# A new opening order: the first weight piece issued by ScalarE, centring in nine parts, and unread products at the start

## What was changed

SyncE's loads are reordered and split (gates, keys and queries, values). The first weight piece and the gain vector are issued on ScalarE's queue behind the first gate. The stages of the opening get another order: the first column stands ahead of the second score, and sums of an item ahead of the next one's score. The centring, three instructions in a row for each of three pieces, becomes nine parts that stand in GpSimd's order behind decays; four of them wait for the keys of an item. A split of a weight in the body becomes two stages, high and low, for two pieces. TensorE begins with 18 matmuls of the averaging matrix with itself, whose result nobody reads.

```diff
+UNREAD = 18
 def opening_stages():
-    out = [("gate", 0), ("gate", 1)] + pre(0) + [("gate", 2), ("score", 0), ("keys", 0)] + pre(1) + [("mask", 0)] + pre(2)
-    out += [("score", 1), ("sums", 0), ("scale", 0), ("keys", 1), ("gate", 3), ("column", 0), ("mask", 1), ("score", 2)]
-    out += [("scale", 1), ("sums", 1), ("centre", 0), ("product", 0), ("keys", 2), ("column", 1)] + pre(3)
-    out += [("mask", 2), ("scale", 2), ("sums", 2), ("score", 3), ("keys", 3), ("high", 0), ("product", 1), ("act high", 0)]
-    out += [("mask", 3), ("sums", 3), ("product", 2), ("act high", 1), ("product", 3), ("low", 0), ("act low", 0)]
-    out += [("act low", 1), ("act", 2), ("gate", 4), ("weight", 1), ("column", 2), ("decay", 4)]
-    return out + [("centre", 1), ("centre", 2)]
+    out = [("gate", 0), ("load", 0), ("gate", 1)] + pre(0) + [("scale", 0), ("gate", 2), ("score", 0), ("keys", 0)]
+    out += pre(1) + [("column", 0), ("mask", 0)] + pre(2) + [("part", 0), ("part", 1), ("part", 2), ("score", 1), ("sums", 0)]
+    out += [("keys", 1), ("mask", 1), ("sums", 1), ("gate", 3), ("score", 2), ("scale", 1), ("keys", 2), ("product", 0)]
+    out += [("high", 0)] + pre(3) + [("mask", 2), ("sums", 2), ("product", 1), ("column", 1), ("part", 3), ("part", 4)]
+    out += [("high", 1), ("score", 3), ("keys", 3), ("mask", 3), ("sums", 3), ("scale", 2), ("product", 2), ("act high", 0)]
+    out += [("act high", 1), ("product", 3), ("low", 0), ("act low", 0), ("act low", 1), ("low", 1), ("act", 2), ("gate", 4)]
+    return out + [("column", 2), ("decay", 4), ("part", 5)]
+PART_AFTER_KEYS = {1: 2, 4: 3, 6: 4, 8: 5}
+PARTS = {("decay", 5): 7, ("keyed", 5): 8}
 def stage_plan():
-    first, then = {0: [("invert", PAIRS)], 1: [("keyed", PAIRS)]}, {}
+    first, then = {0: [("invert", PAIRS)], 1: [("keyed", PAIRS), ("part", 6)]}, {}
...
+            if (what, m) in PARTS:
+                first[at].append(("part", PARTS[what, m]))
...
-    for s, g in ((1, 2), (2, 3), (4, 4), (6, 5)):
-        then.setdefault(s, []).append(("weight", g))
+    for s, what, g in ((1, "high", 2), (2, "weight", 3), (4, "high", 4), (5, "weight", 5)):
+        then.setdefault(s, []).append((what, g))
+    for s, g in ((2, 2), (5, 4)):
+        first[s].append(("low", g))
...
-            load_item(0)
-            for dst, src in ((ident[:, :], identity), (mask[:, :], causal), (rows2[:, :], head_rows), (g_sb[:, :], g_ln)):
-                engine.dma_start(dst, src).then_inc(s_const, 16)
-            load_item(1)
-            load_item(2)
-            load_weight(0, 0)
-            load_item(3)
+            load_gates(0)
+            load_rows(0, ks, k_t)
+            load_gates(1)
+            load_rows(0, qs, q_t)
+            load_const(ident[:, :], identity)
+            load_const(mask[:, :], causal)
+            load_values(0)
+            load_keys(1)
+            load_gates(2)
+            load_values(1)
+            load_keys(2)
+            load_gates(3)
+            load_values(2)
             load_weight(0, 2)
+            load_keys(3)
+            load_values(3)
             load_weight(0, 1)
             load_weight(0, 4)
             load_item(4)
+            load_weight(0, 3)
+            engine.dma_start(rows2[:, :], head_rows).then_inc(s_rows, 16)
             fill_gaps(0)
             load_item(5)
-            load_weight(0, 3)
...
-                    if what == "centre":
-                        centre(0, m)
+                    if what == "part":
+                        if m in PART_AFTER_KEYS:
+                            po.wait_ge(s_kd, PART_AFTER_KEYS[m] + 1)
+                        centre(0, *divmod(m, KD))
...
-            def centre(r, i):
+            def centre(r, i, k):
                 raw = wpiece(2 * i)[3]
                 po.wait_ge(s_mean, r * KD + i + 1)
-                if i and r == 0:
-                    po.wait_ge(s_act, n_in(0, 0))
-                for k in range(KD):
-                    engine.tensor_tensor(raw[:, k, :], raw[:, k, :], w_mean[:, i, :], ALU.subtract).then_inc(s_centred)
+                engine.tensor_tensor(raw[:, k, :], raw[:, k, :], w_mean[:, i, :], ALU.subtract).then_inc(s_centred)
...
+            def load(g):
+                engine.dma_start(wpiece(g)[3], wpiece(g)[0]).then_inc(s_raw[g], 16)
...
+                    if what == "load":
+                        load(m)
+                        engine.dma_start(g_sb[:, :], g_ln).then_inc(s_gain, 16)
...
+            def unread(n):
+                te.wait_ge(s_ones, 4)
+                for _ in range(n):
+                    engine.matmul(hid_banks[1][:, 0:P], mean[:, :], mean[:, :], start=True, stop=True)
...
-                te.wait_ge(s_scaled, KD * (r * KD + i + 1))
...
-                if r == 0 and i == KD - 1:
-                    te.wait_ge(s_k_tok, PAIRS)
+                if r == 0 and i:
+                    te.wait_ge(s_k_tok, BEFORE["column", i]["keys"])
                 for k in range(KD):
+                    te.wait_ge(s_scaled, KD * (r * KD + i) + k + 1)
...
+            unread(UNREAD)
             stages(opening_stages())
             body(0)
```

More of the change, by code:

```diff
@@ L308, in build_program @@
         mix_banks = hid_banks2 + acc
-        s_const = sem("s_const")
+        s_const, s_gain, s_rows = sem("s_const"), sem("s_gain"), sem("s_rows")
         s_f = [sem(f"s_f{i}") for i in range(LR)]
-        s_kqv = [sem(f"s_kqv{i}") for i in range(LR)]
+        s_kq = [sem(f"s_kq{i}") for i in range(LR)]
+        s_v = [sem(f"s_v{i}") for i in range(LR)]
         s_raw = [sem(f"s_raw{g}") for g in range(PIECES)]
@@ L415, in column_bank @@
         def column_bank(r, i):
-            return ring[1] if r == 0 and i == KD - 1 else hid_banks[1]
+            return ring[1] if r == 0 and i else hid_banks[1]
         def y_rows(m):
@@ L447, in load_weight, with load_gates @@
                 engine.dma_start(wpiece(g)[3], wpiece(g)[0]).then_inc(s_raw[g], 16)
-            def load_item(m):
+            def load_gates(m):
                 b, c, chunks, p, i = item(m)
@@ L455, in load_item, with load_rows, load_keys, load_values @@
                 engine.dma_start(fs[:, i, 0:w], f_t[b, p, :, t]).then_inc(s_f[i], 16)
-                engine.dma_start(ks[:, i, 0:w], k_t[b, p, :, t]).then_inc(s_kqv[i], 16)
-                engine.dma_start(qs[:, i, 0:w], q_t[b, p, :, t]).then_inc(s_kqv[i], 16)
-                vd = v_n[b, t, p * PW:(p + 1) * PW].rearrange("(c t) e -> t c e", t=CH)
-                engine.dma_start(vs[:, i, 0:chunks, :], vd).then_inc(s_kqv[i], 16)
+            def load_rows(m, dst, src):
+                b, c, chunks, p, i = item(m)
+                t, w = slice(c * CH, (c + chunks) * CH), chunks * CH
+                engine.dma_start(dst[:, i, 0:w], src[b, p, :, t]).then_inc(s_kq[i], 16)
+            def load_keys(m):
+                load_rows(m, ks, k_t)
+                load_rows(m, qs, q_t)
+            def load_values(m):
+                b, c, chunks, p, i = item(m)
+                t = slice(c * CH, (c + chunks) * CH)
+                vd = v_n[b, t, p * PW:(p + 1) * PW].rearrange("(c t) e -> t c e", t=CH)
+                engine.dma_start(vs[:, i, 0:chunks, :], vd).then_inc(s_v[i], 16)
+            def load_item(m):
+                load_gates(m)
+                load_keys(m)
+                load_values(m)
+            def load_const(dst, src):
+                engine.dma_start(dst, src).then_inc(s_const, 16)
             def fill_gaps(u):
@@ L545, in stages @@
                         po.wait_ge(s_decay, n_scans(m))
-                        po.wait_ge(s_kqv[i], 48 * (m // LR + 1))
+                        po.wait_ge(s_kq[i], 32 * (m // LR + 1))
                         engine.tensor_tensor(part, part, fs[:, i, 0:chunks * CH], ALU.mult).then_inc(s_qd)
-                    if what == "centre":
-                        centre(0, m)
+                    if what == "part":
+                        if m in PART_AFTER_KEYS:
+                            po.wait_ge(s_kd, PART_AFTER_KEYS[m] + 1)
+                        centre(0, *divmod(m, KD))
                     if what == "stats":
                         power(0, m)
-            def centre(r, i):
+            def centre(r, i, k):
                 raw = wpiece(2 * i)[3]
                 po.wait_ge(s_mean, r * KD + i + 1)
-                if i and r == 0:
-                    po.wait_ge(s_act, n_in(0, 0))
-                for k in range(KD):
-                    engine.tensor_tensor(raw[:, k, :], raw[:, k, :], w_mean[:, i, :], ALU.subtract).then_inc(s_centred)
+                engine.tensor_tensor(raw[:, k, :], raw[:, k, :], w_mean[:, i, :], ALU.subtract).then_inc(s_centred)
             def power(r, n):
@@ L589, in _ @@
                 for i in range(KD):
-                    centre(1, i)
+                    for k in range(KD):
+                        centre(1, i, k)
                 block1(1)
@@ L614, in scale @@
                 raw = wpiece(2 * i)[3]
-                ac.wait_ge(s_const, 64)
```

(19 more changed lines are left out.)

## The program it belongs to

```
def _attn_ref(q, k, v, f_logit):                 # q, k, v, f_logit: (4, 8, 768, 48) f32
    f = 1.0 / (1.0 + np.exp(-f_logit))
    for t in range(S):
        state = f[:, :, t, :, None] * state + np.einsum('bhd,bhe->bhde', k[:, :, t], v[:, :, t])
        y[:, :, t] = np.einsum('bhd,bhde->bhe', q[:, :, t], state)

def _moe_ref(x, g_ln, w_ch1, w_ch2):             # x: (4, 768, 384), w_ch1: (384, 1536), w_ch2: (1536, 384)
    xn = (x - mean(x)) / np.sqrt(var(x) + 1e-06) * g_ln
    return x + np.maximum(xn @ w_ch1, 0.0) @ w_ch2

def _moe2_ref(x, w_tok1, w_tok2, w_ch1, w_ch2):  # w_tok1: (768, 256), w_tok2: (256, 768)
    h = np.maximum(x.transpose(0, 2, 1) @ w_tok1, 0.0) @ w_tok2
    u = x + h.transpose(0, 2, 1)
    return u + np.maximum(u @ w_ch1, 0.0) @ w_ch2

x = _moe2_ref(_moe_ref(attention output as (4, 768, 384)))
```

## The kernel as it stood

| | us |
|---|---|
| median of 3 runs | 822.23 (821.65 to 823.22) |
| the profiled execution's own time | 822.82 |
| its span in the trace | 821.0 |
| TensorE matmuls busy | 783.8 (95%) |
| VectorE busy | 419.9 (51%) |
| ScalarE busy | 227.8 (28%) |
| GpSimd busy | 51.7 (6%) |

### One profiled run, no edit

One profiled execution on the slowest core, in us unless ns is written; L12 is line 12 of the kernel. 1 busy time (PEld: TensorE's weight loads), 2 busy tenths in 40 slices (PEclk: granted clock), 3 DMA queues, 4 the chain that ended last, 5 costly groups with the idle time before them and its releaser, 6 DMA issues.

```text
span 821.0 us, 12996 instructions
## 1 busy us (share of the span) xinstructions
PE 783.8 (95%) x5394; PEld 748.0 (91%) x5394; DVE 419.9 (51%) x816; ACT 227.8 (28%) x475; POOL 51.7 (6%) x58
## 2 busy tenths in 40 slices
PE   3879999999999999999999999999999999999995
PEld 2568888899989999899999999999999999999995
DVE  7679688867677676774354365422222222222311
ACT  2634423232332323322332142312121212121210
POOL 1241001001010010100000000000000000000000
PEclk9989999999999999999999999999999999999999
DMA  8741212221221212200201220000000000000000
GB/s 238 202 96 34 78 30 73 65 74 34 66 61 46 73 34 66 63 11 9 78 13 65 77 77 1 1 30 1 30 0 30 1 30 1 30 1 30 20 11 32
DMA packets 37330, 39.19 MB, mean 48 GB/s; under 512 B 16016, under 2 KB 34704, under 8 KB 37264
## 3 DMA queue, kind: packets, MB, share of 16 engines
q1 hardware_dynamic: 37264, 38.29, 16.1%
HBM read 32.38 MB, written 4.72 MB: 45 GB/s over the span
## 4 chain that ended last, share of the span: by engine, by line
PE 85%; DVE 7%; issue 3%; ACT 2%; DMA 1%; SPq 1%; POOL 0%; DVEq 0%; ACTq 0%; POOLq 0%
PE bank L1203 12%; PE bank L1204 12%; PE bank L1205 12%; PE bank L1190 11%; PE bank L1188 11%; PE bank L1189 11%; PE bank L1133 2%; PE bank L1104 2%; PE bank L1095 2%; PE bank L1119 1%; DVE scores L853 1%; PE bank L1259 1%; PE bank L1257 1%; PE bank L1258 1%; DMA w_raw<-in_w_ch 1%
## 5 line engine op out<-in xcount | busy, mean ns | idle before, releaser
L902 DVE SCALAR_TENSOR_TENSOR hid_lo<-bank,hid_hi 128x384 fp32r<-128x384 f32 x192 | 106.5, 555 | 282.7 <-ACT hid_hi L682 282.0
L682 ACT ACTIVATE hid_hi<-bank 128x384 fp32r<-128x384 f32 x192 | 94.4, 492 | 444.5 <-PE bank L1190 444.5
L1203 PE MATMUL bank<-w_hi,hid_hi 128*128 128x384 f32 x576 | 197.7, 343 | 0.9 <-DVE hid_lo L902 0.9
L1188 PE MATMUL bank<-act_hi,w_hi 128*128 128x384 f32 x576 | 195.2, 339 | 1.2 <-DVE hid_lo L902 0.7
L1205 PE MATMUL bank<-w_hi,hid_lo 128*128 128x384 f32 x576 | 193.5, 336 | 0.0
L1204 PE MATMUL bank<-w_lo,hid_hi 128*128 128x384 f32 x576 | 193.4, 336 | 0.0
L1190 PE MATMUL bank<-act_hi,w_lo 128*128 128x384 f32 x576 | 192.9, 335 | 0.0
L1189 PE MATMUL bank<-act_lo,w_hi 128*128 128x384 f32 x576 | 192.4, 334 | 0.0
L1203 PEld LDWEIGHTS bank<-w_hi,hid_hi 128*128 128x128 f32 x576 | 108.6, 189 | 2.0 <-DVE hid_lo L902 1.3
L1188 PEld LDWEIGHTS bank<-act_hi,w_hi 128*128 128x128 f32 x576 | 108.3, 188 | 2.1 <-DVE hid_lo L902 1.1
L1204 PEld LDWEIGHTS bank<-w_lo,hid_hi 128*128 128x128 f32 x576 | 108.7, 189 | 0.0
(11 more groups left out here) (71 smaller groups left out, 673.6 us busy)
## 6 DMA issues: line engine op xcount, KB each, us to landing
fs<-in_f_t SPq DMA_DIRECT2D x32, 168.0 KB, 2.5
ks<-in_k_t SPq DMA_DIRECT2D x32, 168.0 KB, 2.6
qs<-in_q_t SPq DMA_DIRECT2D x32, 168.0 KB, 2.9
vs<-in_v_n SPq DMA_DIRECT2D x32, 144.0 KB, 3.2
w_raw<-in_w_ch SPq DMA_DIRECT2D x6, 768.0 KB, 8.8
w_raw<-in_m_ch SPq DMA_DIRECT2D x6, 768.0 KB, 4.5
out<-o_sb SPq DMA_DIRECT2D x24, 192.0 KB, 1.9
t_raw<-in_w_tok SPq DMA_DIRECT2D x2, 768.0 KB, 5.4
```

Of the source, the lines that this page charges most:

```text
L682: engine.activation(hid_hi[:, t % HID, 0:w], src, ACT.Relu).then_inc(s_hid_hi)
L902: engine.scalar_tensor_tensor(hid_lo[:, t % HID, 0:w], src, 0.0, hid_hi[:, t % HID, 0:w].bitcast(F32), ALU.max, ALU.subtract).then_inc(s_hid)
L1188: engine.matmul(pb, w1_hi[:, k, cols], hi, start=k == 0, stop=False)
L1203: engine.matmul(dst, hid_hi[:, i, cols], w2_hi[:, f, :], start=f == 0, stop=False)
```

## On the chip

Faster: a run takes 1.2% less time than it did.

| | before | after |
|---|---|---|
| median, us | 821.94 (820.76 to 823.22, 4 runs) | 811.38 (809.35 to 815.59, 4 runs) |
| the profiled execution's own time, us | 822.82 | 811.98 |
| its span, us | 821.0 | 810.2 |
| TensorE matmuls busy, us | 783.8 (95%) | 784.5 (97%) |
| VectorE busy, us | 419.9 (51%) | 416.2 (51%) |

The changed kernel takes 0.9879 of the time before (95% interval 0.9848 to 0.9909), 10.6 us less by the medians. (The 822.23 us given further up for the kernel before is the median of three of these four runs.)

What follows compares the result with a forecast made beforehand. TensorE is busy almost without a break from about 70 us, so only the first 70 us can give time. 4 + 5 + 1.7 less 2, nearly 9 us, gave 813.5 us, within 808 to 818.5.

Steps and rivals of the forecast that it cites:

- The opening, 4 us: Before the first up matmul: early weight piece and column ahead of score 1 remove most of VectorE's 4.94 us idle; 4 us.
- The wait, 5 us: At item 4's key multiplication: spreading the six centring instructions removes score 4's wait of 5.02 us; 5 us gained.
- the clock, 1.7 us: TensorE from 56 to 60 us, at granted clock 0.56: without the idle time before, about 1.7 us come back.
- the body behind: After the opening: claimed to give no more, since VectorE is nearly full up to 70 us.
- Less 2 us: Nine centring parts, 1.24 us each, still cost VectorE something where they meet it: 2 us in sum, subtracted.
- The way to a slower end: Nine parts stall VectorE 11.2 us, early transfer delays first items, clock still drops: near 828 us; chance of slower 0.04.

## Looking back

### Why the prediction was right

The forecast was 813.5 us within 808 to 818.5, as a sum of 4 us from the opening, 5 from a wait behind the centring, 1.7 from the clock, less 2 for the parts. The kernel took 811.38 us against 821.94.

**The main cause is in two parts of about the same size.** The first is the row of six centring instructions on GpSimd, which in the kernel before made VectorE's key multiplication of item 4 take 5.40 us in place of 0.55, made TensorE wait 5.02 us for it, and left TensorE at half clock from 52.7 to 59.5 us. With the row put back into the changed kernel the time rose from 811.4 to 816.4 us, and the stall (4.87 us), the wait (4.38 us) and the half clock (0.50 from 48 to 52 us) came back with it; with the spread parts as the only change to the kernel before it fell from 821.6 to 816.0 us. The second is the shorter opening: the first up matmul (the first product of the stream behind the opening) starts at 36.67 us in place of 41.29, and with the row put back, so that the rest of the change acts alone, the kernel still ran in 816.4 us against 821.6. The experiments show the opening as a whole; how its gain divides among the early transfer, the order and the clock they leave open.

The lines of the kernel before on which the first part rests, a timeline and a window (the one behind it, from 56 to 60 us, reads 0.56):

```profile
48.92 5.40 DVE L805 TENSOR_TENSOR ks<-ks,inv 112x384 f32<-112x384 f32 x1
```

```profile
52.00:56.00 4.00, 1.62 (x13) 1.40 (x13) 2.79 (x2) 0.00 (x0) 1.91 (x2) 0.58 0.00 0
```

**The opening, 4 us.** Foretold from VectorE's idle 4.94 us, behind a column that stood too late; it measured 4.6 us in the trace. The idle time went as said: in the changed kernel VectorE is busy 30.35 of the 36.67 us ahead of the first up matmul, before 29.29 of 41.29. The early transfer has its share: with the weight piece issued by SyncE again the first up matmul came 2.9 us later and the median rose by 3.3 us, with intervals that just overlap. The order has a share in the trace: without that early transfer and without unread products the first up matmul still came at 38.03 us. By the time alone it is not shown: that kernel took 814.86 us, and the kernel before with only the parts spread 815.97, with ranges that overlap. The shares do not add up in single executions, because where a half-clock stretch falls in the opening moves the first up matmul by 1.5 to 2 us.

A rival that the prediction did not price is TensorE's clock in the opening. The kernel before has two slow stretches there: its first column took 4.52 us, which in a profile at full clock (the kernel with the split of weight piece 5 at its old step) takes 2.84, and from 32.2 to 35.6 us it ran at half clock with TensorE busy throughout:

```profile
32.00:36.00 4.00, 4.00 (x37) 2.93 (x37) 2.52 (x8) 1.82 (x2) 0.00 (x0) 0.57 0.87 230
```

```profile
11.69 2.84 PE L1099 MATMUL bank<-w_raw,mean 128*128 128x512 f32 x6
```

The changed kernel's opening has only the first, a column of 4.45 us. Half of 3.4 us, 1.7, is therefore an estimate of what the clock may have in the 4.6. The kernel without the unread products had two slow stretches again, and its first up matmul, at 40.08 us, came only 1.2 us ahead of the kernel before's. Whether the missing stretch follows from the new order or fell so in these executions no run decides.

**The wait, 5 us, and the clock, 1.7 us.** The wait was foretold from TensorE's 5.02 us behind the stalled key multiplication, and it was right: score 4 of the changed kernel follows the keys with no idle time. The clock was the mis-sized term. It counted only the window from 56 to 60 us at a granted 0.56. The half clock lasted from TensorE's return at 54.4 to 59.5 us with TensorE busy nearly throughout, so half of 5.1 us, 2.5, could come back (an estimate). Wait and clock together, 7.5 us, answer to the 7.2 us that the changed kernel gained between up matmuls 2 and 3.

**What the sum left out.** The prediction held that the body behind could give no more. But another 1.3 us were gained between the first up matmul and the third: in the kernel before TensorE waited 0.94 us there (at 45.94 us) for a low hidden part, and in the changed kernel it does not. In the trace the gains come to 13.1 us where the sum has 10.7, and what was lost again to 3.0 where it has 2: part of the error cancelled, and that is luck.

**Less 2 us.** The size was near and the cause was mostly wrong, so the nearness is luck. The prediction laid it to parts that still meet VectorE. They do: by the trace of the changed kernel five VectorE instructions are longer than usual by 0.25, 0.45, 0.96, 0.52 and 0.29 us, 2.5 in sum, where before three were longer by 4.85, 0.83 and 1.07. But most of what was lost again was lost elsewhere. Of a lead of 13.1 us over the kernel before, 0.6 us went between up matmuls 3 and 4, where the foretold cause can be seen: TensorE waits 1.31 us at 51.23 us for a low hidden part that stands on VectorE behind an instruction which a centring part lengthened by 0.52 us. Another 2.4 us went between 7 and 8, where the split of weight piece 5, moved a step forward, makes VectorE wait 1.78 us for ScalarE, and the low part, a scan and a reciprocal then stand in front of the hidden part for which TensorE waits 2.12 us. With that split back at its old step the wait was gone and that kernel's lead of 11.1 us held. Its time, 810.6 us, is too near 811.4 to be told from it, so the loss is shown in the trace and not in the time.

**The way to a slower end** that the prediction named needed every part to stall VectorE for its length, late first items and a fallen clock, near 828 us. The parts cost VectorE 2.5 us in place of 11.2. The early transfer did delay a load, item 1's queries, which landed 8.9 us after their issue at 4.54 us and left VectorE idle for 1.81 us (with the piece issued by SyncE again VectorE took up item 1's keys at 11.71 us in place of 13.54, without idle time); that stayed below what the opening won.

**How a part holds VectorE** is seen in the trace of the changed kernel: a state multiplication (0.31 us alone) that began at 29.80 us, under a part of 1.27 us from 29.63, took 1.27 us and so ended 0.17 us behind that part, although the next part followed at once:

```profile
29.63 2.57 POOL L602 TENSOR_TENSOR w_raw<-w_raw,w_mean 128x512 f32<-128x512 f32 x2 [3.70 <-ACT w_mean L668]
29.80 1.27 DVE L874 TENSOR_TENSOR state<-sums,fs 112x144 f32<-112x144 f32 x1
```

The Trainium skill's page "SBUF — State Buffer", in its section "SBUF: two separate sides", says that a VectorE instruction with two SBUF inputs and a GpSimd instruction that reads SBUF share a pair of ports under an exclusive lock: the one that starts first has it for its whole instruction, and the other blocks. The trace agrees for that instruction. For the row of six VectorE was held longer than one instruction: the key multiplication that began at 48.92 us ended at 54.32, behind the whole row, which ended at 53.91. Not every row does this. In the kernel before, a state multiplication that began at 25.27 us, under a row of three from 23.74 to 27.54, took 1.14 us and ended at 26.41, inside the row. What decides between the two is not shown.

### What to carry to other kernels

When a VectorE instruction of two SBUF operands is ten times its usual length, look at what GpSimd runs under it: a row of GpSimd instructions can hold it to the row's end (5.40 us in place of 0.55 here), and the same work set apart, some of its pieces behind the VectorE instruction that they would hit, gave 5.0 to 5.6 us back without doing less. Count the half clock from the moment TensorE returns to work until it rises, not by the window that happens to be tabulated. Follow the lead of the same instruction through both kernels: here it shows a gain of 13 us of which 3 were lost again, and where, although the sum alone looks as foretold.

### What the runs showed of the hardware

The place of a half-clock stretch is not fixed by the program. The changed kernel and the one with the split at its old step have the same opening up to the first up matmul; the one showed the stretch from 13.4 to 16.8 us, the other from 19.8 to 26.6, and they started the first up matmul at 36.67 and 38.17 us. The kernel with the row put back, whose opening differs only by two parts from 29 us on, showed it from 13.0 to 16.4 us and started at 36.29. The changed kernel's four runs spread from 809.35 to 815.59 us; in the slowest the mean granted clock was 0.987, in the others 0.995 or 0.996. One profile of an opening is therefore weak evidence for a difference under 2 us.

The windows' clock does not show TensorE's first slow stretch. In the kernel before it reads 1.00 from 8 to 12 us, while twelve score products there take 1.65 us; at 23 us, also at 1.00, twelve take 0.94. With the unread products in front the scores at 10 us took 0.94.
